# Second product of the expert layers: small matmuls one by one between the large ones, instead of in rows

## The chip, the cores and the metric

The kernel runs on one core of one Trainium2 chip. The metric is the device time of one execution in microseconds, from the first to the last instruction on that core. A run gives one time; the median of three runs of the kernel before is 1733.26 us.

## What is computed

A linear-recurrence attention (4 batches, 8 heads, 768 steps, head size 48) gives x of 3072 rows by 384. Two expert layers follow, each with 8 experts of weights w1 (384 x 1024) and w2 (1024 x 384), all in float32:

```
# layer 1: one expert per row
logits = x @ w_gate + modality_bias[modality_id]
e_idx = argmax(logits);  gate_w = softmax(logits)[e_idx]
for e in range(E):
    mask = e_idx == e
    h = maximum(x[mask] @ w1[e], 0)
    out[mask] = gate_w[mask] * (h @ w2[e])

# layer 2: two experts per row, with noise on the logits
noisy = x @ w_gate + log1p(exp(x @ w_noise)) * noise
top2 = the two largest of noisy;  top2_w = softmax over the two
for e in range(E):
    for k in range(2):
        mask = top2[:, k] == e
        h = maximum(x[mask] @ w1[e], 0)
        out[mask] += top2_w[mask, k] * (h @ w2[e])
```

The logits of the second router are linear in the output of layer 1, so the kernel computes them in layer 1, tile by tile.

## The kernel before

After the attention, `expert_phase` is run twice. It sorts the rows by expert into tiles of 128 rows that each belong to one expert: at most 31 tiles in layer 1 and 55 in layer 2 (`NT`). The five engines then run one loop over the tiles each, and semaphores tie the loops together. The order of the work within a loop is written out by hand. Nothing is scheduled by a planner.

For a tile t the work is:

- POOL gathers the rows into xg (an indirect DMA, L940), up to three tiles ahead. A gather of tile t+3 waits until the transposes of tile t+2 have read xg.
- PE transposes xg into TX (`t_x`, L1020, 3 transposes of 128 x 128). ACT copies TX into xH in the rounded fp32r type (L1133) and DVE computes the rest xL = TX - xH (L1387).
- PE computes the first product in `g_1` (L1033): two halves of 9 matmuls of 128 x 512, from xH and xL against the high and low parts of w1 (WH, WLr). ACT applies the maximum with 0 and writes h (L1143).
- PE transposes h into TH (`t_h`, L1058, 8 transposes in two halves). ACT makes hH (L1138) and DVE hL (L1394).
- PE computes the second product in `g_2` (L1049): 24 matmuls of 128 x 384. DVE scales it by the gate weight into y (L1404 in layer 1; L1407 in layer 2, where the rows already in the output, gathered by POOL into part at L964, are added). POOL scatters y (L972).
- In layer 1 PE also transposes y into TY (`t_y`, L1065, 3 transposes), ACT makes yT (L1147), PE computes the second router's logits into LG (`l_g`, L1073, 3 matmuls, which the trace shows as 6 instructions) and ACT copies them out (L1151).

PE's tile loop interleaves the tiles: while tile t is in its second product, tile t+1 is in its first and tile t+2 is transposed:

```
def tile(t, before, n1, n2):
    if n1: g_1(t + 1)
    if first and before: t_y(t - 1)
    if n2: t_x(t + 2)
    g_2(t, before)
    if first and before: l_g(t - 1, before != "first")
    if n1: t_h(t + 1)
```

(`first` is true in layer 1.) `g_1` and `g_2` each begin with two loads of table entries (the weight slot, and how many weights must have been split), which set registers of PE's queue; then they wait for the data. DVE's loop is, in order, the split of newly loaded weights into WH and WLr (`in_split`, L1377 and L1379, in a few tiles only), xL, y and hL. ACT's is h, xH, yT, hH, logits. Three experts' weights lie in the core at a time. SP loads the next expert's when the last tile of one has ended its second product.

Of the kernel before, what the change touches and what calls it, by code (L numbers as in the profile page):

```python
# [18 lines left out]
NE = 8  # L19
# [8 lines left out]
KD = DM // 128  # L28
KF = F // 128
# [695 lines left out]
def expert_phase(nc, layer, P, cols, L, x_in, WL, WLr, WH, s_w, experts, x_out, modality=None, bias=None,  # L725
# [10 lines left out]
    first = layer == 1  # L736
    NT = NT1 if first else NT2
    K = 1 if first else 2
    NJ = K * N // 128
    with ExitStack() as ctx:  # L740
# [11 lines left out]
        ident = sb("ident", [128, 128])  # L752
# [52 lines left out]
        y = room[:, KF:KF + KD, :].rearrange("p k x -> p (k x)")  # L805
# [5 lines left out]
        TX = pb("TX")  # L811
# [187 lines left out]
        @block.tensor  # L999
        def _(pe):  # L1000
            pe.wait_ge(s_c, 9 if first else 8)
            pe.wait_ge(s_pre, 1)
            flat = ohs[:].rearrange("p c e -> p (c e)")
            pe.matmul(G1[0][0:P, 0:cols * NE], tri[:], flat, start=True, stop=True)
            pe.matmul(G1[1][0:P, 0:cols * NE], ones[:], flat, start=True, stop=True).then_inc(s_cum, 1)
            for k in range(K):
                for n, (c0, c1) in enumerate(GROUPS):
                    pe.wait_ge(s_one, k * len(GROUPS) + n + 1)
                    for c in range(c0, c1):
                        m = pe.matmul(G2[:, 0:2 * NT], lo1[:, c, :], pay[:, c].rearrange("p a t -> p (a t)"),  # L1010
                                      start=(k == 0 and c == 0), stop=(k == K - 1 and c == cols - 1))
                    m.then_inc(s_map, 1)
            pe.wait_ge(s_tab, 1)
            if first:
                pe.wait_ge(s_in, 64)

            def t_x(t):
                pe.wait_ge(s_xg, 16 * t + 16)
                for k in range(KD):
                    m = pe.transpose(TX[:, k * 128:(k + 1) * 128], xg[:, k * 128:(k + 1) * 128], ident[:])  # L1020
                m.then_inc(s_tx, 1)

            def g_1(t):
                slot = pe.value_load(tab[0:1, 0, bass.ds(t, 1)], min_val=0, max_val=RW - 1)
                split = pe.value_load(tab[0:1, 1, bass.ds(t, 1)], min_val=1, max_val=NE)
                pe.wait_ge(s_lo1, split)
                pe.wait_ge(s_xt, t + 1)
                for j in range(2):
                    n = 0
                    for k in range(KD):  # L1030
                        at = slice(k * F + j * 512, k * F + (j + 1) * 512)
                        for x, w in ((xH, WH), (xH, WLr), (xL, WH)):
                            m = pe.matmul(G1[j][:], x[:, k * 128:(k + 1) * 128], w[:, bass.ds(slot, 1), at],  # L1033
                                          start=(n == 0), stop=(n == 3 * KD - 1))
                            n += 1
                    m.then_inc(s_g1, 1)

            def g_2(t, later):
                slot = pe.value_load(tab[0:1, 0, bass.ds(t, 1)], min_val=0, max_val=RW - 1)
                split = pe.value_load(tab[0:1, 1, bass.ds(t, 1)], min_val=1, max_val=NE)  # L1040
                pe.wait_ge(s_lo2, split)
                pe.wait_ge(s_ht, 2 * t + 2)
                if later:
                    pe.wait_ge(s_y, t)
                n = 0
                for k in range(KF):
                    at = slice(W1E + k * DM, W1E + (k + 1) * DM)
                    for x, w in ((hH, WH), (hH, WLr), (hL, WH)):
                        m = pe.matmul(G2[:, 0:DM], x[:, k * 128:(k + 1) * 128], w[:, bass.ds(slot, 1), at],  # L1049
                                      start=(n == 0), stop=(n == 3 * KF - 1))  # L1050
                        n += 1
                m.then_inc(s_g2, 1)

            def t_h(t):
                for j in range(2):
                    pe.wait_ge(s_h, 2 * t + 1 + j)
                    for k in range(4):
                        m = pe.transpose(TH[j][:, k * 128:(k + 1) * 128],  # L1058
                                         h[:, (4 * j + k) * 128:(4 * j + k + 1) * 128], ident[:])
                    m.then_inc(s_th, 1)  # L1060

            def t_y(t):
                pe.wait_ge(s_y, t + 1)
                for k in range(KD):
                    m = pe.transpose(TY[:, k * 128:(k + 1) * 128], y[:, k * 128:(k + 1) * 128], ident[:])  # L1065
                m.then_inc(s_ty, 1)

            def l_g(t, later):
                pe.wait_ge(s_yt, t + 1)
                if later:  # L1070
                    pe.wait_ge(s_le, t)
                for k in range(KD):
                    m = pe.matmul(LG[:, 0:2 * NE], yT[:, k, :], wg2[:, k, :], start=(k == 0), stop=(k == KD - 1))  # L1073
                m.then_inc(s_lg, 1)

            def tile(t, before, n1, n2):

                if n1:
                    g_1(t + 1)
                if first and before:  # L1080
                    t_y(t - 1)
                if n2:
                    t_x(t + 2)
                g_2(t, before)
                if first and before:
                    l_g(t - 1, before != "first")
                if n1:
                    t_h(t + 1)

            t_x(0)  # L1090
            g_1(0)
            t_x(1)
            t_h(0)
            tile(0, False, True, True)
            tile(1, "first", True, True)
            with pe.Fori(2, NT - 2) as t:
                tile(t, True, True, True)
            tile(NT - 2, True, True, False)
            tile(NT - 1, True, False, False)
            if first:  # L1100
                t_y(NT - 1)
                l_g(NT - 1, True)

        @block.scalar
        def _(act):
# [26 lines left out]
                    act.wait_ge(s_g1, 2 * t)  # L1132
                act.activation(xH[:], TX[:, 0:DM], ACT.Copy).then_inc(s_xh, 1)  # L1133

            def h_high(t):
                for j in range(2):
                    act.wait_ge(s_th, 2 * t + 1 + j)
                    act.activation(hH[:, j * 512:(j + 1) * 512], TH[j][:], ACT.Copy).then_inc(s_hh, 1)  # L1138
# [14 lines left out]
            def tile(t, before, n1, n2):  # L1153
                if n1:
                    h_copy(t + 1)
                if n2:
                    x_high(t + 2, True)
                if first and before:
                    y_t(t - 1)
                if n1:  # L1160
                    h_high(t + 1)
                if first and before:
                    logits(t - 1)

            x_high(0, False)
            h_copy(0)
            x_high(1, True)
            h_high(0)
            tile(0, False, True, True)
            with act.Fori(1, NT - 2) as t:  # L1170
                tile(t, True, True, True)
# [260 lines left out]


ACT_AT = {1: 8, 2: 1, 3: 18}


def bass_attention_moe_moe2(nc, q, k, v, a_re, a_im, moe_modality_id, moe_w_gate, moe_modality_bias, moe_w1, moe_w2,
# [45 lines left out]
```

## Time and profile before

| | |
|---|---|
| runs | 1733.26, 1732.32, 1737.77 us; median 1733.26 us |
| the profiled execution: span from first to last instruction (the only time it has) | 1734.8 us |
| PE busy | 1331.4 us, 77% |
| weight loads (PEld) busy | 1220.3 us, 70% |
| DVE, POOL, ACT busy | 827.3, 681.2, 429.7 us |
| second product (L1049), 3 x 688 matmuls | 240.2 + 232.7 + 232.6 us |
| first product (L1033), 3 x 516 matmuls | 213.8 + 205.6 + 205.3 us |
| transposes of h (L1058), 688 | 90.3 us |

The attention lies ahead of about 650 us, layer 1 from about 700 to 1050, the routing of layer 2 up to about 1160, and layer 2 from there to the end. Busy times of matmuls overlap, since one starts before the one before has ended; so starts say more than durations. A row with a releaser in brackets gives the idle time ahead of an instruction and what ended it. "issue" is time for which the profile shows no other cause.

### The profile page before, as it was taken

Reading aid. Unit: us, or ns where it says so; the run is one execution under the profiler, and the core shown is the slowest. Engines: PE = TensorE matmul, PEld = TensorE weight load, DVE = VectorE, ACT = ScalarE, POOL = GpSimd, SP = SyncE. Lnnn points to the kernel's source line nnn. Section 1 sums busy time; section 2 is a strip of 40 time slices with the busy share of each in tenths; the row PEclk is TensorE's granted clock in tenths of the full one; section 3 lists DMA queues with packets and bytes.
Section 4 is the critical chain, followed back from the end, with each engine's and each line's share of the span. In section 5 each row is a group of like instructions: output and inputs, shape, how many; then the busy total and the mean of one; then the engine's idle time right before and its main releaser. Section 6 shows DMA issues by size and latency. Waiting matters only on the chain. (4 is left out here: it accounts for less than half of the span.)

```text
span 1734.8 us, 27809 instructions
## 1 busy us (share of the span) xinstructions
PE 1331.4 (77%) x7697; PEld 1220.3 (70%) x7698; DVE 827.3 (48%) x1313; ACT 429.7 (25%) x819; POOL 681.2 (39%) x1023
## 2 busy tenths in 40 slices
PE   0005799964999932899999981069998999999997
PEld 0004699953999932789999971059887888888896
DVE  7989477989222249242222244972334334242222
ACT  3007222027100030223322223102222222222221
POOL 2768121879000045243333323603344444343332
PEclk9999755559555555899999996579999999999999
DMA  5002472212462230211111024201332323311110
GB/s 221 0 0 89 120 232 54 68 33 86 140 203 69 62 117 0 87 37 37 30 37 37 24 76 143 78 13 55 127 105 78 123 71 102 123 53 58 51 50 6
DMA packets 105782, 134.40 MB, mean 77 GB/s; under 512 B 60630, under 2 KB 82861, under 8 KB 105216
## 3 DMA queue, kind: packets, MB, share of 16 engines
q1 hardware_dynamic: 90208, 95.83, 17.4%
q0 software_dynamic: 15520, 37.89, 6.8%
q8 instruction: 29, 0.48, 0.1%
q14 instruction: 25, 0.20, 0.0%
HBM read 100.66 MB, written 35.78 MB: 79 GB/s over the span
## 5 line engine op out<-in xcount | busy, mean ns | idle before, releaser
L1049 PE MATMUL G<-WH,hH 128*128 x688 | 240.2, 349 | 23.6 <-issue 13.4
L1049 PE MATMUL G<-WH,hL 128*128 x688 | 232.7, 338 | 0.0
L1049 PE MATMUL G<-WLr,hH 128*128 x688 | 232.6, 338 | 0.0
L1033 PE MATMUL G<-WH,xH 128*128 x516 | 213.8, 414 | 16.5 <-DVE WLr L1379 8.4
L1033 PE MATMUL G<-WLr,xH 128*128 x516 | 205.6, 398 | 0.0
L1033 PE MATMUL G<-WH,xL 128*128 x516 | 205.3, 398 | 0.0
L1138 ACT ACTIVATE hH<-TH 128x512 fp32r<-128x512 f32 x172 | 93.5, 596 | 373.7 <-PE TH L1058 373.7
L1387 DVE TENSOR_TENSOR xL<-TX,xH 128x384 fp32r<-128x384 f32 x86 | 47.9, 557 | 268.7 <-ACT xH L1133 264.6
L1143 ACT ACTIVATE room<-G 128x512 f32<-128x512 f32 x172 | 102.9, 598 | 276.8 <-PE G L1033 276.8
L1049 PEld LDWEIGHTS G<-WH,hH 128*128 128x128 f32 x688 | 129.2, 188 | 29.5 <-issue 29.5
L1407 DVE SCALAR_TENSOR_TENSOR room<-G,smap,part 128x384 f32<-128x384 f32 x55 | 34.0, 618 | 211.8 <-DMA part<-out_dram,ixs 115.0
L648 PE MATMUL Y<-V,P 96*96 96x48 f32 x512 | 130.3, 353 | 2.8 <-DMA V<-in_v_dram 2.0
L650 PE MATMUL Y<-Z,QT 96*96 96x48 f32 x512 | 130.1, 353 | 0.0
L1049 PEld LDWEIGHTS G<-WLr,hH 128*128 128x128 f32 x688 | 129.4, 188 | 0.0
L1049 PEld LDWEIGHTS G<-WH,hL 128*128 128x128 f32 x688 | 129.2, 188 | 0.0
L1033 PEld LDWEIGHTS G<-WH,xH 128*128 128x128 f32 x516 | 98.3, 190 | 39.4 <-issue 19.1
L1394 DVE TENSOR_TENSOR hL<-TH,hH 128x512 fp32r<-128x512 f32 x172 | 110.6, 685 | 31.9 <-ACT hH L1138 31.7
L344 POOL TENSOR_TENSOR sq<-X,Gd 96x384 f32<-96x384 f32 x28 | 23.5, 841 | 257.0 <-DVE X L562 257.0
L940 POOL DMA_INDIRECT xg<-x,ixg x86 | 89.0, 1035 | 74.2 <-POOL ixg L937 74.2
L1033 PEld LDWEIGHTS G<-WH,xL 128*128 128x128 f32 x516 | 98.1, 190 | 23.9
L1033 PEld LDWEIGHTS G<-WLr,xH 128*128 128x128 f32 x516 | 98.5, 191 | 19.8
L972 POOL DMA_INDIRECT out_dram<-room,ixs x55 | 56.2, 1022 | 141.4 <-issue 141.4
(235 smaller groups left out, 2588.6 us busy)
## 6 DMA issues: line engine op xcount, KB each, us to landing
WL<-in_moe_w_dram SPq DMA_DIRECT2D x26, 1536.0 KB, 6.7
k_scaled<-stage SPq DMA_DIRECT2D x32, 288.0 KB, 2.1
KN<-k_scaled SPq DMA_DIRECT2D x28, 288.0 KB, 3.7
WL<-in_a_re_dram SPq DMA_DIRECT2D x16, 288.0 KB, 5.0
WL<-in_a_im_dram SPq DMA_DIRECT2D x16, 288.0 KB, 6.0
WL<-in_q_dram SPq DMA_DIRECT2D x2, 2304.0 KB, 10.7
WL<-in_k_dram SPq DMA_DIRECT2D x2, 2304.0 KB, 13.5
V<-in_v_dram SPq DMA_DIRECT2D x32, 144.0 KB, 3.6
```

The costliest lines, as they stand in the source:

```text
L344: g.tensor_tensor(Zd, X[:], Gd[:, bl * H:(bl + 1) * H, c:c + 1].to_broadcast([W2, H, D]), ALU.mult).then_inc(s_zd, 1)
L648: pe.matmul(Y[0:C, h * D:(h + 1) * D], P[:, h // HG, h % HG, :], V[:, g % 2, h, :], start=True, stop=False)
L650: last = pe.matmul(Y[0:C, h * D:(h + 1) * D], QT[:, column(n, h), :], Z[:, bl, h, :], start=False, stop=True)
L940: g.indirect_dma_start(out=xg[:], out_offset=None, in_=x_in, in_offset=bass.IndirectOffsetOnAxis(ap=ixg[:], axis=0), bounds_check=N - 1, o ...
L972: g.indirect_dma_start(out=x_out, out_offset=bass.IndirectOffsetOnAxis(ap=ixs[:], axis=0), in_=y, in_offset=None, bounds_check=N - 1, oob_ ...
L1033: m = pe.matmul(G1[j][:], x[:, k * 128:(k + 1) * 128], w[:, bass.ds(slot, 1), at], start=(n == 0), stop=(n == 3 * KD - 1))
L1049: m = pe.matmul(G2[:, 0:DM], x[:, k * 128:(k + 1) * 128], w[:, bass.ds(slot, 1), at], start=(n == 0), stop=(n == 3 * KF - 1))
L1138: act.activation(hH[:, j * 512:(j + 1) * 512], TH[j][:], ACT.Copy).then_inc(s_hh, 1)
L1143: act.activation(h[:, j * 512:(j + 1) * 512], G1[j][:], ACT.Relu).then_inc(s_h, 1)
L1387: dve.tensor_tensor(xL[:], TX[:, 0:DM], xH[:].bitcast(F32), ALU.subtract).then_inc(s_xt, 1)
L1394: dve.tensor_tensor(hL[:, at], TH[j][:], hH[:, at].bitcast(F32), ALU.subtract).then_inc(s_ht, 1)
L1407: dve.scalar_tensor_tensor(out=y, in0=G2[:, 0:DM], scalar=w, in1=part[:], op0=ALU.mult, op1=ALU.add).then_inc(s_y, 1)
```

## The change

The functions `t_y`, `t_x`, `t_h` and `l_g` are no longer called for a whole tile within the loop. `g_2` is folded into `tile`, and after each of its matmuls but the last a function `between` may put one small operation. The table at the end sets where: transposes of x after matmuls 0 to 2, of y after 3 to 5, of h after 6 to 13, and logit matmuls after 17, 19 and 21. The waits go with the first operation of each kind. The first tile's transposes of h and the last tile's y and logits keep their rows. Since TH of tile t+1 is now ready before the second product of tile t has ended, ACT's `h_high` gets a wait for that end, so that hH isn't overwritten while it is read.

```
+            def between(t, n, before, n1, n2):
+                if n2 and X_AT <= n < X_AT + KD:
+                    k = n - X_AT
+                    if k == 0:
+                        pe.wait_ge(s_xg, 16 * (t + 2) + 16)
+                    m = pe.transpose(TX[:, k * 128:(k + 1) * 128], xg[:, k * 128:(k + 1) * 128], ident[:])
+                    if k == KD - 1:
+                        m.then_inc(s_tx, 1)
...
+                if n1 and H_AT <= n < H_AT + KF:
+                    j, k = divmod(n - H_AT, KF // 2)
+                    if k == 0:
+                        pe.wait_ge(s_h, 2 * (t + 1) + 1 + j)
+                    m = turned_h(j, k)
+                    if k == KF // 2 - 1:
+                        m.then_inc(s_th, 1)
...
-            def g_2(t, later):
+            def tile(t, before, n1, n2):
+                if n1:
+                    g_1(t + 1)
                 slot = pe.value_load(tab[0:1, 0, bass.ds(t, 1)], min_val=0, max_val=RW - 1)
...
+                        if n == 3 * KF - 1:
+                            m.then_inc(s_g2, 1)
+                        else:
+                            between(t, n, before, n1, n2)
                         n += 1
-                m.then_inc(s_g2, 1)
...
-            def h_high(t):
+            def h_high(t, before):
+                if before:
+                    act.wait_ge(s_g2, t)
...
+X_AT, Y_AT, H_AT, LG_AT = 0, 3, 6, (17, 19, 21)
```

PE, in layer 1's loop, from the transposes of x into the second product, before. `room` holds h, y and yT; `tab` is the table of weight slots; `G` is the bank of either product; rows named ISA set registers.

```order
L1020 MATMUL TX<-ident,xg 128x128 [waits s_xg1]
L1020 MATMUL TX<-ident,xg 128x128 x2
L1039 ISA
L1039 TENSOR_LOAD tab
L1039 ISA x2
L1040 ISA
L1040 TENSOR_LOAD tab
L1040 ISA x2
L1042 ISA [waits s_lo21]
L1049 ISA [waits s_y1,s_ht1]
L1049 MATMUL G_1<-WH,hH_5943 128x384
```

The same place in the changed kernel:

```order
L1085 ISA
L1085 TENSOR_LOAD tab
L1085 ISA x2
L1086 ISA
L1086 TENSOR_LOAD tab
L1086 ISA x2
L1088 ISA [waits s_lo21]
L1095 ISA [waits s_y1,s_ht1]
L1095 MATMUL G_1<-WH,hH_5943 128x384
L1054 ISA
L1055 MATMUL TX<-ident,xg 128x128 [waits s_xg1]
```

The transposes of x, with their wait for xg, moved from ahead of the two table loads to behind the first matmul of the second product.

PE, further on in the same second product of the changed kernel, at the transposes of h (TH):

```order
L1095 MATMUL G_1<-WH,hH_5943 128x384
L1068 ISA
L1046 MATMUL TH_1<-ident,room 128x128 [waits s_h1]
L1095 REGISTER_ALU
L1095 MATMUL G_1<-WLr,hH_5943 128x384
L1046 MATMUL TH_1<-ident,room 128x128
L1095 MATMUL G_1<-WH,hL_5944 128x384
L1046 MATMUL TH_1<-ident,room 128x128
```

Before, eight of these stood in one row behind the last matmul of the second product; now one stands behind each of eight matmuls of it.

ACT, in layer 1's loop of the changed kernel, from xH to the logits' copy:

```order
L1158 ISA [waits s_tx1]
L1159 ACTIVATE xH<-TX 128x384 [waits s_g11]
L1175 ACTIVATE room<-TY 128x384 [waits s_ty1]
L1166 ACTIVATE hH_5943<-TH_1 128x512 [waits s_th1,s_g21]
L1166 ACTIVATE hH_5943<-TH_1 128x512 [waits s_th1]
L1179 ISA [waits s_lg1]
L1179 ACTIVATE L<-LG 128x16
```

ACT's order is as before. New is the wait s_g21, the end of the second product, on the first half of hH.

## Rows read from the trace of the kernel before

**Rows 1.** The profile's page, its first line.

```profile
span 1734.8 us, 27809 instructions
```

**Rows 2.** Stretches: length, busy us of PE, PEld, DVE, ACT, POOL, then granted clock.

```profile
1625.00:1650.00 25.00, 25.00 (x137) 22.53 (x136) 6.09 (x11) 6.91 (x13) 9.39 (x14) 1.00 0.14 44
1250.00:1275.00 25.00, 22.43 (x117) 19.15 (x116) 15.78 (x14) 6.04 (x11) 14.01 (x11) 1.00 0.15 52
```

**Rows 3.** Timeline of a layer-2 tile: start, duration, engine, line, operation, count.

```profile
1413.22 0.49 PE L1020 MATMUL TX<-ident,xg 128*128 128x128 f32 x3
...
1413.44 0.19 PEld L1049 LDWEIGHTS G<-WH,hH 128*128 128x128 f32 x1
...
1413.72 0.34 PE L1049 MATMUL G<-WLr,hH 128*128 x1
...
1417.60 0.34 PE L1049 MATMUL G<-WH,hL 128*128 x1
1417.77 1.04 PE L1058 MATMUL TH<-ident,room 128*128 128x128 f32 x8
...
1418.88 0.40 PE L1033 MATMUL G<-WLr,xH 128*128 x1
...
1422.62 0.39 PE L1033 MATMUL G<-WH,xL 128*128 x1
1422.85 0.49 PE L1020 MATMUL TX<-ident,xg 128*128 128x128 f32 x3
```

**Rows 4.** Timeline of a layer-1 tile: logits and the transposes behind them.

```profile
838.21 0.74 PE L1073 MATMUL LG<-wg,room 128*128 128x16 f32 x6
...
838.79 0.31 PE L1058 MATMUL TH<-ident,room 128*128 128x128 f32 x1
```

**Rows 5.** Instructions of lines L1033, L1049 and L1058: duration ns min/median/max.

```profile
L1033 PE MATMUL G<-WLr,xH x516: 387/394/628, 702.9 to 1714.3; 128*128 x172
...
L1049 PE MATMUL G<-WLr,hH x688: 331/337/343, 716.0 to 1725.8; 128*128 x172
...
L1058 PEld LDWEIGHTS TH<-ident,room x688: 137/141/224, 709.0 to 1719.6; 128*128 128x128 f32 x172
L1058 PE MATMUL TH<-ident,room x688: 270/272/328, 709.1 to 1719.7; 128*128 128x128 f32 x172
```

**Rows 6.** Waits over the whole span: us in total, times, longest.

```profile
DVE room L1407 <- DMA part<-out_dram,ixs: 115.0, 26, 7.4
...
PEld G L1049 <- issue: 29.5, 25, 2.0
...
PE G L1033 <- DVE WLr L1379: 8.4, 1, 8.4
```

**Rows 7.** Timeline of tiles that wait, with idle time and its releaser.

```profile
1042.15 0.44 PE L1049 MATMUL G<-WH,hH 128*128 x1 [1.48 <-DVE hL L1394]
...
1240.48 0.62 DVE L1407 SCALAR_TENSOR_TENSOR room<-G,smap,part 128x384 f32<-128x384 f32 x1 [7.11 <-DMA part<-out_dram,ixs]
...
1258.34 0.55 DVE L1387 TENSOR_TENSOR xL<-TX,xH 128x384 fp32r<-128x384 f32 x1
...
1262.10 1.28 DVE L1394 TENSOR_TENSOR hL<-TH,hH 128x512 fp32r<-128x512 f32 x2
...
1263.54 0.31 PEld L1020 LDWEIGHTS TX<-ident,xg 128*128 128x128 f32 x3 [0.47 <-DMA xg<-x,ixg]
...
1273.19 1.28 DVE L1394 TENSOR_TENSOR hL<-TH,hH 128x512 fp32r<-128x512 f32 x2
...
1570.49 0.43 PE L1049 MATMUL G<-WH,hH 128*128 x1 [0.80 <-issue]
```

**Rows 8.** The chain that ended last, in order of time, in the same zone.

```profile
1259.04 4.46 PE G L1033 x18
1264.09 1.42 issue
...
1280.91 0.87 PE TH L1058 x8
```

More of the change, by code:

```diff
@@ L1036, in g_1, with t_h_first, turned_h @@
                     m.then_inc(s_g1, 1)
-            def g_2(t, later):
+            def t_h_first(t):
+                for j in range(2):
+                    pe.wait_ge(s_h, 2 * t + 1 + j)
+                    for k in range(4):
+                        m = turned_h(j, k)
+                    m.then_inc(s_th, 1)
+            def turned_h(j, k):
+                return pe.transpose(TH[j][:, k * 128:(k + 1) * 128],
+                                    h[:, (4 * j + k) * 128:(4 * j + k + 1) * 128], ident[:])
+            def between(t, n, before, n1, n2):
[6 more added lines that the diff above has]
+                        m.then_inc(s_tx, 1)
+                if first and before and Y_AT <= n < Y_AT + KD:
+                    k = n - Y_AT
+                    if k == 0:
+                        pe.wait_ge(s_y, t)
+                    m = pe.transpose(TY[:, k * 128:(k + 1) * 128], y[:, k * 128:(k + 1) * 128], ident[:])
+                    if k == KD - 1:
+                        m.then_inc(s_ty, 1)
+                if n1 and H_AT <= n < H_AT + KF:
+                    j, k = divmod(n - H_AT, KF // 2)
+                    if k == 0:
+                        pe.wait_ge(s_h, 2 * (t + 1) + 1 + j)
+                    m = turned_h(j, k)
+                    if k == KF // 2 - 1:
+                        m.then_inc(s_th, 1)
+                if first and before and n in LG_AT:
+                    k = LG_AT.index(n)
+                    if k == 0:
+                        pe.wait_ge(s_yt, t)
+                        if before != "first":
+                            pe.wait_ge(s_le, t - 1)
+                    m = pe.matmul(LG[:, 0:2 * NE], yT[:, k, :], wg2[:, k, :], start=(k == 0), stop=(k == KD - 1))
+                    if k == KD - 1:
+                        m.then_inc(s_lg, 1)
+            def tile(t, before, n1, n2):
+                if n1:
+                    g_1(t + 1)
                 slot = pe.value_load(tab[0:1, 0, bass.ds(t, 1)], min_val=0, max_val=RW - 1)
@@ L1042, in g_2 @@
                 pe.wait_ge(s_ht, 2 * t + 2)
-                if later:
+                if before:
                     pe.wait_ge(s_y, t)
@@ L1050, in g_2 @@
                                       start=(n == 0), stop=(n == 3 * KF - 1))
+                        if n == 3 * KF - 1:
+                            m.then_inc(s_g2, 1)
+                        else:
+                            between(t, n, before, n1, n2)
                         n += 1
-                m.then_inc(s_g2, 1)
[L1054 to L1060, printed above, removed]
             def t_y(t):
@@ L1066, in t_y, with l_g @@
                 m.then_inc(s_ty, 1)
-            def l_g(t, later):
+            def l_g(t):
                 pe.wait_ge(s_yt, t + 1)
-                if later:
-                    pe.wait_ge(s_le, t)
+                pe.wait_ge(s_le, t)
                 for k in range(KD):
@@ L1074, in l_g @@
                 m.then_inc(s_lg, 1)
[L1076 to L1088, printed above, removed]
             t_x(0)
@@ L1092, in _ @@
             t_x(1)
-            t_h(0)
+            t_h_first(0)
             tile(0, False, True, True)
@@ L1101, in _ @@
                 t_y(NT - 1)
-                l_g(NT - 1, True)
+                l_g(NT - 1)
         @block.scalar
@@ L1133, in x_high @@
                 act.activation(xH[:], TX[:, 0:DM], ACT.Copy).then_inc(s_xh, 1)
-            def h_high(t):
+            def h_high(t, before):
+                if before:
+                    act.wait_ge(s_g2, t)
                 for j in range(2):
@@ L1160, in tile @@
                 if n1:
-                    h_high(t + 1)
+                    h_high(t + 1, True)
                 if first and before:
@@ L1167, in _ @@
             x_high(1, True)
-            h_high(0)
+            h_high(0, False)
             tile(0, False, True, True)
```

## The prediction

> **What bounds the kernel now.** I read the page first. The span is 1734.8 us [rows 1]. I then split the span by stretches of 25 us. In the two expert layers most stretches show PE busy for the whole 25.00 us at a granted clock of 1.00, which is the 2.4 GHz level. Where experts are exchanged, PE drops to 22.43 us and DVE rises to 15.78 us [rows 2]. So PE sets the pace of a tile. Any gain must come from PE time per tile, or from the few tiles in which PE waits.
>
> One tile of layer 2 in order of time [rows 3] runs from TX at 1413.22 to the next TX at 1422.85, which is 9.63 us. The rows of transposes in it are TX (3 from 1413.22) and TH (8 from 1417.77). Matmuls of the second product (G2) start every (1417.60 - 1413.72) / 22 = 0.176 us, those of the first (G1) every (1422.62 - 1418.88) / 16 = 0.234 us. The TH row costs 1418.88 - 1417.77 - 0.234 = 0.88 us, 0.110 each. The TX row costs 1413.72 - 1413.22 - 0.176 = 0.32 us, 0.108 each. The sum 24 x 0.176 + 18 x 0.234 + 11 x 0.11 = 9.65 closes: no gap is left in the tile (0.02 is rounding). In layer 1, TY adds three transposes, and the logits take six instructions in 0.58 us (838.21 to 838.79 [rows 4]).
>
> **Part 1, the transposes leave their rows.** Every transpose and logit matmul stays, so the question is what a lone transpose costs between two large matmuls. Both of its edges are in the trace [rows 3]. The first of a row comes 0.23 us after the last G1 matmul (1422.62 to 1422.85), that matmul's own spacing, so nothing is added before it. After the last of a row (about 1413.44, two steps of 0.11 after 1413.22) the G2 matmul really streams at 1413.72 - 0.176 = 1413.544, thus 0.104 us later. A lone transpose is those two edges: 0.104 to 0.11, as in the row. The durations agree [rows 5]: 512 columns show 394 ns, 384 columns 337, a transpose 272. With 57 ns per 128 columns the transpose weighs as about 238 columns, some 106 ns, so its own stream fills the 0.11. (Ends are modelled there, so this is support and not proof.) I take **0** for the 8 x 84 TH, 3 x 82 TX and 3 x 30 TY moved: 1008 transposes.
>
> The bounds are these. If the 0.11 were a weight load and a lone transpose hid it, it would cost only the 57 ns of 128 columns: 1008 x 0.053 = 53 us less. If each change of kind exposed the longer weight load of a large matmul (0.19 us [rows 3] against 0.14 [rows 5]), it would add 0.05 x 1008 = 50 us. I stay at 0 because the two edges are measured and neither end is.
>
> The Trainium skill (page "TensorE: Matmul & The Clock Gate", section "Part 2: What happens when you issue a matmul") states that PE pulls the next weight load ahead under a running matmul. Taken alone this rule would let the loads of lone transposes vanish and give the 53 us. In this trace the load after a row (1413.44) starts when the last transpose does, and not before [rows 3], so it cannot be pulled any further ahead.
>
> The logits come in pairs now, each one load pair after a large matmul: 0.21 a pair by the 0.104 edge, 0.63 a tile against 0.58: +0.05 x 30 = **+1.5 us**.
>
> **Part 2, the end of G2 moves against its tile.** TX, TH (and TY, logits) now lie inside G2, so its last matmul comes 0.88 us later in a layer-2 tile, and about 1.5 us later in layer 1, while the tile's length stays. From there hang DVE's y, the scatter and the part gather; and ACT's hH now waits for that same end, where it waited for TH. From the end of G2 to the next G2 there were 0.88 + 4.19 + 0.33 = 5.4 us; now there are 4.19. In that time y (0.62), hH and hL (1.28) need about 2.2 us. So an undisturbed tile hides this: **0**. The cover that is gone is 1.2 us a tile, and that matters where y is late.
>
> **Part 3, the tiles that wait.** DVE waits 115.0 us for part in 26 tiles, up to 7.4 us at a time; 29.5 us in 25 waits before G2 are put to issue [rows 6]. There are five such zones in layer 2, all alike; I work the one at 1240 to 1282 [rows 7, 8]. Two things delay G2 there. First, y waits for part. Second, TX waits for xg until 1263.54, and then PE shows 1.42 us of issue ahead of G2, from 1264.09 to 1265.51. The two loads of the tile's table entries stand behind the TX wait on PE's queue. In the new order they stand ahead of that wait, so this bubble goes. Next late is hL.
>
> The zone, new: y and all that hangs on it start 0.88 later (first y 1240.48, now 1241.36). xL then ends at 1259.77, G1 starts at 1259.9 (before 1259.04) and ends at 1264.1. hL ends at 1263.38 + 0.88 = 1264.26, so G2 starts at 1264.6 (before 1265.6). It ends with its transposes at 1270.05. xL is ready at 1270.8, G1 runs from 1270.95 to 1275.14, hL holds G2 to 1275.7, and it ends at 1281.1. Before, the same point (TH done, the row at 1280.91 and 0.87) was 1281.8. So the bubbles give back about 1.5 and the later y takes 0.9: 0.6 us a zone, give or take 0.2. Five zones, at 0.64: **-3.2**. Three lone waits are of the xg kind without a late y, one at 1570.49 [rows 7] and two early in layer 1: 0.8 us of idle at that row, taken three times: **-2.4**.
>
> **Part 4, the ends of the layers.** Near the end of layer 1, PE waits 8.40 us for DVE's WLr, which stands behind hL on DVE [rows 6]; hL comes 0.6 us later. In the last tile G2 waits for hL until 1042.15 [rows 7], and TY used that wait; now hH starts only after G2's end: +0.5. TY and one logit group move inside the last G2: 0.33 + 0.62 = +0.95, and y and the last TY follow. Together **+2.0**. At the end of layer 2 the last hL comes **+0.4** later.
>
> **Sum:** 0 + 1.5 - 3.2 - 2.4 + 2.0 + 0.4 = -1.7 us. The profiled span is 1.5 us above the median of the three runs (1733.26). The sum is a difference, so I carry it to the median: **1731.6 us**. A difference under 0.3% (5.2 us) can't be told from none.
>
> **The rivals.**
>
> *A lone transpose is cheaper* (0.053 us hidden each): 1733.3 - 53 = 1680 us. For it: only rows were ever run, never a lone one. Against it: the 0.104 edge and the 106 ns stream. Chance 0.09.
>
> *The waits shrink by more than I worked out.* The waits before G2 put to issue are 29.5 us [rows 6]. If the order of the gathers or of DVE's splits falls out better too, a third more could go, some 10 us: about 1722 us. Chance 0.16.
>
> *Lost slack, the other side: slower.* y later than about 2.0 us after G2's end (4.19 less 2.2) now stops PE; before it took 3.2 us. If the bubble does not go but comes back inside G2, since a late xg stops PE after the first matmul with the load queue run dry, each zone loses 1.2 for the cover and 0.9 for the later y. With six places, 12.6 us; with +3.9 from the ends and logits and no give-back: about 1750 us; half of the 12.6 gives 1743. It decides wherever xg lands after G2's first matmul. For it: at 1263.54 xg lands later than G1 ends. Against it: hL is as late there. Chance 0.18.
>
> *Changes of kind cost* (0.05 us each): 1733 + 50 = 1783 us. Against it: no edge shows it. Chance 0.04.
>
> *The change doesn't do what it says*: the listing of the order shows the transposes alone between matmuls, so this gets nothing.
>
> **How the numbers follow.** My forecast has 0.53; its own range is 1726 to 1738. The chance of a gain over 0.3%: 0.09, plus 0.13 of the shrinking waits, plus 0.03 of my own lower edge: 0.25. Slower: 0.15 of the lost slack, 0.04, and 0.03 of my upper edge: 0.22. The rest, 0.53, is no difference. The range from 1714 to 1750 holds the forecast, the shrunken waits and the lost slack, and leaves out the two prices of a lone transpose (0.13) and a little beyond.
>
> **What would show it.** In the changed profile a layer-2 tile should still take 9.63 us and a layer-1 tile 10.6, and a large G2 matmul after a lone transpose should start 0.28 us after the one before, at a granted clock of 1.00. The 1.0 to 1.4 us issue gaps between TX and G2 should be gone, and G2 should be released by hL in the zones. I am wrong if the undisturbed tile changes by over 0.05 us (then the price of a lone transpose was wrong: 84 tiles make 4 us of it), or if the wait for part or hL grows by over 1 us a zone.

## The result, and the profile after

The changed kernel takes 1745.92 us (median of 1741.76, 1750.13, 1746.32 and 1745.52). The kernel before, run beside it, takes 1734.45 us. The recorded ratio of the runs is 1.0076 [1.0050, 1.0102]; the two medians lie 11.5 us, or 0.66%, apart. So the changed kernel is slower, inside the range of the prediction and on the other side of its forecast.

The first line of the page and the stretches that answer to [rows 1, 2], with three short ones added (length, busy us of PE, PEld, DVE, ACT, POOL, granted clock):

```profile
span 1740.0 us, 27893 instructions
```

```profile
1625.00:1650.00 25.00, 25.00 (x136) 22.27 (x135) 6.55 (x11) 7.23 (x13) 8.98 (x12) 1.00 0.17 51
1250.00:1275.00 25.00, 23.64 (x130) 21.01 (x129) 14.95 (x12) 5.93 (x11) 14.57 (x12) 0.98 0.15 47
1245.00:1250.00 5.00, 3.57 (x16) 3.29 (x17) 1.83 (x4) 0.49 (x1) 1.42 (x3) 0.75 0.10 39
1040.00:1045.00 5.00, 4.87 (x16) 4.63 (x17) 0.00 (x0) 0.49 (x1) 1.80 (x4) 0.50 0.02 1
1726.00:1730.00 4.00, 4.00 (x17) 4.00 (x17) 0.00 (x0) 0.00 (x0) 1.22 (x2) 0.65 0.02 0
```

The undisturbed stretch at 1625 is as it was. New are the last three stretches, in which PE works at a granted clock of 0.50 to 0.75, thus partly or wholly at 1.2 GHz instead of 2.4. In the kernel before the granted clock of 1040 to 1045 and of 1721 to 1726, the ends of the two layers, is 1.00.

A layer-2 tile of the changed kernel, in order of time (start, duration, operation), answers to [rows 3]:

```profile
1602.33 0.34 PE L1095 MATMUL G<-WH,hH 128*128 x1
...
1602.54 0.42 PE L1095 MATMUL G<-WLr,hH 128*128 x1
1602.80 0.27 PE L1055 MATMUL TX<-ident,xg 128*128 128x128 f32 x1
1602.82 0.42 PE L1095 MATMUL G<-WH,hL 128*128 x1
...
1607.43 0.34 PE L1095 MATMUL G<-WLr,hH 128*128 x1
1607.61 0.34 PE L1095 MATMUL G<-WH,hL 128*128 x1
...
1611.97 0.34 PE L1095 MATMUL G<-WH,hH 128*128 x1
```

From 1602.33 to 1611.97 are 9.64 us (before 9.63). With a transpose between them, two large matmuls start 1602.82 - 1602.54 = 0.28 us apart, without one 1607.61 - 1607.43 = 0.18. The price of a single transpose is 0.10 to 0.11 us, the same as in a row.

The waits that answer to [rows 6] (us in total, times, longest):

```profile
DVE room L1435 <- DMA part<-out_dram,ixs: 95.2, 19, 8.9
...
PEld G L1095 <- issue: 25.1, 14, 3.9
PE G L1095 <- DVE hL L1422: 19.9, 9, 3.5
...
PE G L1033 <- DVE WLr L1407: 8.8, 1, 8.8
```

DVE waits less for part, and the longest waits are longer. PE's own wait for hL was 10.1 us in 8 times, at most 1.8 us, and is now 19.9 us in 9, at most 3.5:

```profile
PE G L1049 <- DVE hL L1394: 10.1, 8, 1.8
```

That was the row of the kernel before. The starts of the first matmul of each first product give the time by part (us). The attention ahead of them is the same code; the first of these starts is 702.28 in the profiled execution of the kernel before and 692.47 in this one (691.5 to 702.3 over all kernels here), which is why the two spans differ by 5.2 us only, and the expert layers by 15.0. The last row of the table ends with the last matmul.

| Part of the expert layers | before | after |
|---|---|---|
| first tile of layer 1 | 18.53 | 18.91 |
| tiles 2 to 4 | 32.41 | 32.97 |
| tile 5 (DVE splits an expert's weights) | 12.21 | 16.38 |
| tiles 6 to 28 | 243.84 | 245.48 |
| tile 29 (waits for WLr) | 19.25 | 19.65 |
| last tile of layer 1, and routing of layer 2 | 132.63 | 136.95 |
| first tile of layer 2 | 17.83 | 19.19 |
| five zones of four tiles that wait | 222.18 | 223.04 |
| the lone wait in layer 2 | 10.70 | 10.15 |
| 31 undisturbed tiles | 298.60 | 298.64 |
| last tile of layer 2 | 15.84 | 17.65 |
| sum | 1024.02 | 1039.01 |

The first tiles of the layers vary by 1.3 and 1.4 us among all kernels below, with no visible tie to the edits; the other rows are the result. Three lines make 10.3 of the 15.0 us: tile 5, the end of layer 1 and the end of layer 2 (+4.2, +4.3, +1.8). The zones, which were to pay for the rest, gave nothing.

In a zone of the changed kernel (timeline, idle time and releaser in brackets), against 1.12 us of idle at 1242.67 in the kernel before:

```profile
1246.43 0.44 PE L1095 MATMUL G<-WH,hH 128*128 x1 [2.31 <-DVE hL L1422]
...
1248.61 0.67 PE L1095 MATMUL G<-WLr,hH 128*128 x1
1249.14 0.67 PE L1095 MATMUL G<-WH,hL 128*128 x1
```

After 2.31 us of idle the second product starts at the full level, falls to the lower one about a microsecond later, and then two matmuls with a transpose between them start 0.53 us apart instead of 0.28. The ends of the layers show the same:

```profile
1040.13 0.68 PE L1095 MATMUL G<-WH,hH 128*128 x1 [2.25 <-DVE hL L1422]
...
1725.51 0.68 PE L1095 MATMUL G<-WH,hH 128*128 x1 [2.25 <-DVE hL L1422]
```

In the kernel before, the idle was 1.48 us at the first of these places [rows 7], and at the second:

```profile
1721.82 0.44 PE L1049 MATMUL G<-WH,hH 128*128 x1 [1.81 <-DVE hL L1394]
```

### The profile page after: what moved, and what is told of

The parts are those of the page before. It is cut to its first block and busy times, and to the rows that moved or that the text cites. A ratio compares the mean times of both kernels' runs of the same rounds, so it can differ in the third digit from the quotient of the medians.

```text
span 1740.0 us, 27893 instructions
## 1 busy us (share of the span) xinstructions
PE 1330.7 (76%) x7697; PEld 1208.5 (69%) x7698; DVE 821.8 (47%) x1313; ACT 438.1 (25%) x819; POOL 689.6 (40%) x1023
## 5 line engine op out<-in xcount | busy, mean ns | idle before, releaser
L1095 PE MATMUL G<-WH,hH 128*128 x688 | 263.9, 384 | 20.1 <-DVE hL L1422 19.9
L1095 PE MATMUL G<-WH,hL 128*128 x688 | 270.3, 393 | 0.0
L1095 PE MATMUL G<-WLr,hH 128*128 x688 | 270.1, 393 | 0.0
L1033 PE MATMUL G<-WH,xH 128*128 x516 | 207.7, 403 | 20.8 <-DVE xL L1415 12.0
L1033 PE MATMUL G<-WLr,xH 128*128 x516 | 206.2, 400 | 0.0
L1033 PE MATMUL G<-WH,xL 128*128 x516 | 205.9, 399 | 0.0
L1046 PE MATMUL TH<-ident,room 128*128 128x128 f32 x688 | 187.2, 275 | 0.0
L1095 PEld LDWEIGHTS G<-WH,hH 128*128 128x128 f32 x688 | 132.7, 193 | 33.1 <-issue 25.1
L1033 PEld LDWEIGHTS G<-WH,xH 128*128 128x128 f32 x516 | 98.6, 191 | 44.3 <-issue 24.3
L1033 PEld LDWEIGHTS G<-WH,xL 128*128 128x128 f32 x516 | 98.4, 191 | 24.1
L1033 PEld LDWEIGHTS G<-WLr,xH 128*128 128x128 f32 x516 | 98.6, 191 | 20.3
```

The costliest lines, as they stand in the source:

```text
L1046: return pe.transpose(TH[j][:, k * 128:(k + 1) * 128], h[:, (4 * j + k) * 128:(4 * j + k + 1) * 128], ident[:])
```

## The theory and its rivals

Theory: with the small operations inside the second product, PE has no work of its own left while y, hH and hL are made. Each wait for hL grows by about the cover that left (0.88 us for the row of h): from 1.0 to 1.8 us to 1.9 to 2.3 us, and to 3.4 and 3.5 us in two zones where part came later as well (see E7). Behind such an idle the granted clock falls, and the matmuls that follow run at half speed. Rivals: the single operations themselves cost; a late xg now stops PE inside the second product; the longer idle costs in proportion, whatever the clock. The runs below test them. Each ratio is to the kernel before, run beside it on the same chip.

| Kernel | ratio, 95% interval | mean zone (us) | tile 5 | end of layer 1 | last tile of layer 2 |
|---|---|---|---|---|---|
| before | 1 | 44.44 | 12.21 | 132.63 | 15.84 |
| changed | 1.0076 [1.0050, 1.0102] | 44.61 | 16.38 | 136.95 | 17.65 |
| E1, h in a row | 1.0013 [0.9994, 1.0032] | 43.42 | 15.87 | 136.71 | 15.82 |
| E2, only h single | 1.0088 [1.0058, 1.0117] | 45.26 | 18.55 | 132.76 | 17.73 |
| E3, only x single | 0.9961 [0.9942, 0.9981] | 43.36 | 12.52 | 133.82 | 15.82 |
| E4, idle filled | 1.0038 [1.0017, 1.0059] | 44.59 | 16.38 | 134.30 | 16.19 |
| E5, loads first | 0.9962 [0.9948, 0.9977] | 43.09 | 11.57 | 134.62 | 15.83 |
| E6, split waits | 1.0058 [1.0038, 1.0078] | 44.53 | 14.94 | 137.04 | 17.69 |
| E7, half of h single | 1.0033 [1.0013, 1.0053] | 43.69 | 15.83 | 135.81 | 17.38 |
| E8, changed, hL ahead of y | 1.0131 [1.0093, 1.0169] | 45.51 | 17.69 | 138.16 | 16.77 |
| E9, E5, hL ahead of y | 1.0019 [1.0001, 1.0038] | 43.84 | 14.38 | 135.49 | 16.41 |

(Where a zone begins a tile earlier, that tile's time over 9.63 us is counted in. The end of layer 1 holds the routing, too.)

## E1: the transposes of h back in a row

```
-                if n1 and H_AT <= n < H_AT + KF:
+                if False and n1 and H_AT <= n < H_AT + KF:
...
                         n += 1
+                if n1:
+                    t_h_first(t + 1)
...
-                if before:
-                    act.wait_ge(s_g2, t)
```

> The changed kernel with the transposes of h back in a row behind the second product (and without ACT's wait for that product's end); x, y and the logits stay single. Theory (cover and clock): the row of h is work that PE has left while y, hH and hL are made; with it back the idle ahead of the second product falls from 2.1 to 2.3 us to about 1.3 us, the granted clock stays at 1.00 behind it, and the table loads stay ahead of the wait for xg. So four zones of layer 2 and one tile of layer 1 win back 1.7 to 4 us each and the layers' ends some 4 us: 1731 us, from 1727 to 1736 (the changed kernel 1746). Rival 'single operations cost': 8 x 84 of the 1008 transposes leave, the 3 x 112 and the logits stay, so about a third to a half of the 11.5 us remains: 1738 to 1740. Rival 'a late xg inside the second product stops PE': nothing of that changes, so 1744 to 1747.

Measured: 1.0013, which is 0.6% below the changed kernel. In layer 2 the theory holds: the idle of the first zone is 1.22 us again and the stretch behind it has a granted clock of 1.00.

```profile
1245.15 0.44 PE L1095 MATMUL G<-WH,hH 128*128 x1 [1.22 <-DVE hL L1422]
```

```profile
1244.00:1248.00 4.00, 2.85 (x17) 2.81 (x18) 1.55 (x3) 1.05 (x2) 1.20 (x2) 1.00 0.12 49
1041.00:1046.00 5.00, 4.87 (x20) 4.75 (x21) 0.00 (x0) 0.49 (x1) 1.36 (x3) 0.66 0.02 1
```

A zone takes 43.42 us, 1.19 less than in the changed kernel and 1.02 less than before, and the last tile of layer 2 is 15.82 again. "Single operations cost" falls, since 336 single transposes and the logits stay and an undisturbed tile is 9.63 us. But my figure of 1731 us was too low: tile 5 and the end of layer 1 win back only 0.5 and 0.2 us. The lower line is that end: idle of 1.81 us, then a clock of 0.66. In layer 1 the row of y and that of the logits were cover as well, and they are still single here. Another part of that row is no cover at all: behind the 8.4 us in which PE waits for WLr, 14 matmuls of the last first product run at the lower level in E1, 7 in the changed kernel and 6 in the kernel before, so that it takes 6.83, 5.50 and 5.36 us from its first start to its last. Over all kernels that number goes from 6 to 14, with no visible tie to the edits, so the column for the end of layer 1 carries up to 1.5 us of this. Which row covers which wait is what E2 and E3 show.

## E2: only the transposes of h single

```
-                if n2 and X_AT <= n < X_AT + KD:
+                if False and n2 and X_AT <= n < X_AT + KD:
...
+                if first and before:
+                    t_y(t - 1)
+                if n2:
+                    t_x(t + 2)
                 slot = pe.value_load(tab[0:1, 0, bass.ds(t, 1)], min_val=0, max_val=RW - 1)
...
+                if first and before:
+                    l_g(t - 1, before != "first")
```

> Only the transposes of h stand single (with ACT's wait for the second product's end); x and y in rows ahead of the second product, the logits in a row behind it. Theory (cover and clock): the cover is still gone in layer 2, so the idle of 2.1 to 2.3 us and the fall of the granted clock stay there; the bubble between the transposes of x and the second product (1.0 to 1.4 us of issue before) comes back; in layer 1 the logits' row gives 0.58 us of cover back: 1744 to 1750 us. Rival 'single operations cost': 1740 to 1743. Rival 'a late xg inside the second product': xg's wait is ahead of it again, so 1733 to 1737.

Measured: 1.0088, as slow as the changed kernel or slower; both rivals are off. Single transposes of h alone carry the loss. The end of layer 1 is 132.76 us, as before, with y's row in the wait. But in the zones I was wrong on how it costs:

```profile
1239.76 0.55 PE L1020 MATMUL TX<-ident,xg 128*128 128x128 f32 x3 [0.66 <-DMA xg<-x,ixg]
1241.61 0.44 PE L1099 MATMUL G<-WH,hH 128*128 x1 [1.30 <-DVE hL L1429]
```

```profile
1241.00:1246.00 5.00, 4.39 (x28) 4.28 (x29) 0.76 (x2) 0.00 (x0) 2.35 (x4) 1.00 0.10 39
```

The row of x cuts the idle into 0.66 and 1.30 us, and the clock holds, here and in four of the five zones. The zone is 0.8 us longer than before all the same. The bubble behind x is in both kernels, and in the four zones without a fall the zone is no shorter than in the one with it (44.80 us), so these 0.8 us are the lost cover as time. It can cost in two ways, then: as time, and as a clock that falls where the idle is in one piece.

## E3: only the transposes of x single

```
-                if first and before and Y_AT <= n < Y_AT + KD:
+                if False and first and before and Y_AT <= n < Y_AT + KD:
...
-                if n1 and H_AT <= n < H_AT + KF:
+                if False and n1 and H_AT <= n < H_AT + KF:
...
-                if first and before and n in LG_AT:
+                if False and first and before and n in LG_AT:
```

(y, the logits and h have their rows as in the kernel before, and ACT has no wait for s_g2.)

> Only the transposes of x stand single; y, h and logits in rows as before. Theory (cover and clock): the end of the second product stands only 0.33 us later against its tile and 8 to 11 transposes still cover, so no clock falls; the bubble goes as in Part 3: 1728 to 1733 us, a little below the kernel before. Rival 'a late xg inside the second product stops PE': 1740 to 1748. Rival 'single operations cost': 1735 to 1737.

Measured: 0.9961, 0.4% faster than the kernel before. Zones take 43.36 us, tile 5 12.52, and the end of layer 2 is as before. That of layer 1 is 1.2 us longer: its last second product is as before, but 13 matmuls of the first product behind the wait for WLr run at the lower level, where it was 6. "A late xg inside the second product stops PE" falls as the cause of the loss: x stands there in this kernel, PE waits for it twice, 1.1 us in all, and the kernel is faster. One part of the change is a gain.

## E4: the idle ahead of the last second products filled

```
+                if not n1:
+                    for _ in range(12):
+                        pe.matmul(TX[:, 0:384], xH[:, 0:128], xH[:, 0:384], start=True, stop=True)
                 slot = pe.value_load(tab[0:1, 0, bass.ds(t, 1)], min_val=0, max_val=RW - 1)
```

> The changed kernel, with 12 more matmuls of 128x384 that no one reads on PE ahead of the last tile's second product in each layer, in time that PE otherwise waits for hL (2.25 us). It adds work and leaves nothing out. Theory (the idle lets the clock fall): the granted clock stays at 1.00 there, so the last second product takes about 5.3 us in layer 1 (7.8 in the changed kernel) and 4.3 us in layer 2 (5.9): some 4 us less than the changed kernel, 1740 to 1744. Rival 'the clock falls for another reason, or the slow matmuls are not due to the idle': no gain, 1746 to 1750, durations of 0.68 us stay.

```profile
1045.57 2.25 PE L1087 MATMUL TX<-xH 128*128 128x384 f32 x12
...
1047.98 0.43 PE L1098 MATMUL G<-WH,hH 128*128 x1 [0.16 <-issue]
```

```profile
1048.00:1053.00 5.00, 5.00 (x32) 4.94 (x33) 0.00 (x0) 0.49 (x1) 1.65 (x4) 1.00 0.01 1
1730.00:1734.00 4.00, 3.86 (x22) 3.63 (x21) 0.15 (x1) 0.00 (x0) 1.93 (x3) 1.00 0.01 0
```

This is the strongest evidence that the idle makes the clock fall. PE does 2.25 us of useless work in the same wait, the granted clock of what follows is 1.00 instead of 0.50 and 0.65, and the last tiles win 2.65 and 1.46 us, 4.1 together, as expected. Both ends held here; without the filling both fell in the changed kernel and in E6, which has the same order there. The time fell by 0.0038 of 1734, some 6.6 us; the difference of 2.5 us is within the two intervals.

## E5: the table loads ahead of the rows, and nothing else

```
                 if n1:
                     g_1(t + 1)
+                slot = pe.value_load(tab[0:1, 0, bass.ds(t, 1)], min_val=0, max_val=RW - 1)
+                split = pe.value_load(tab[0:1, 1, bass.ds(t, 1)], min_val=1, max_val=NE)
                 if first and before:
                     t_y(t - 1)
                 if n2:
                     t_x(t + 2)
-                g_2(t, before)
+                g_2(t, before, slot, split)
```

> The kernel before, all rows as they were; only the two table loads of the second product stand ahead of the rows of y and x, not behind the wait for xg. Theory: what the kernel with only x single gained (0.39% against the kernel before) is this bubble alone, 1.0 to 1.4 us of issue a time, and not the single transposes: the zones of layer 2 fall from 44.4 to about 43 us each, the ratio to the kernel before is 0.995 to 0.998. Rival 'x gains because its transposes stand behind the first matmul of the second product, where a late xg holds less': nothing changes here, 0.999 to 1.001.

Measured: 0.9962, the same as E3, with every transpose in its row. A zone takes 43.09 us (-1.35). The waits of PE and its loads ahead of the second product:

```profile
PEld G L1047 <- issue: 9.1, 8, 2.0
PE G L1047 <- DVE hL L1394: 5.8, 6, 1.8
PE G L1047 <- issue: 1.5, 1, 1.5
```

Before they were 29.5 us of issue for the loads [rows 6] and, for PE, 13.4 in 16 times:

```profile
PE G L1049 <- issue: 13.4, 16, 1.5
```

So all that the change gained is the bubble of Part 3, and two table loads put ahead of a wait fetch it. No transpose needs to be single for it. The end of layer 1 is 2.0 us longer than before all the same: the clock fell there behind 1.49 us of idle, and the last second product takes 5.69 us from first start to last instead of 4.16. E5 and E3 are the versions that beat both kernels.

## E6: DVE's split waits for POOL's two copies

Tile 5 lost 4.2 us, and E1 and E2 did not mend it. There xg lands late. POOL and DVE in the changed kernel, in order of time:

```profile
738.24 1.76 DVE L1405 CAST WH<-WL  x1 [2.25 <-issue]
738.47 1.57 POOL L948 COPY ixs<-idx 128x1 uint32 x1 [1.77 <-DMA x<-room,ixs]
...
745.57 3.36 DVE L1407 TENSOR_TENSOR WLr<-WL,WH  x1
745.65 3.31 POOL L937 COPY ixg<-idx 128x1 uint32 x1
...
749.83 1.01 POOL L940 DMA_INDIRECT xg<-x,ixg  x1 [0.86 <-DVE room L1432]
...
753.00 0.47 PE L1055 MATMUL TX<-ident,xg 128*128 128x128 f32 x1 [1.77 <-DMA xg<-x,ixg]
```

And in the kernel before:

```profile
745.90 0.18 POOL L948 COPY ixs<-idx 128x1 uint32 x1 [1.79 <-DMA x<-room,ixs]
...
746.43 1.76 DVE L1377 CAST WH<-WL  x1 [2.09 <-issue]
...
752.49 2.12 POOL L940 DMA_INDIRECT xg<-x,ixg  x1 [0.86 <-POOL ixg L937]
```

POOL's copy of 128 indices takes 0.18 us where it starts 0.53 us ahead of DVE's cast, and 1.57 where it starts 0.23 us behind it: it then ends with the cast (738.24 + 1.76 = 740.00). From there POOL's steps fall into DVE's later ones, the copy for xg takes 3.31 us and ends with the second split (748.93), and the gather starts 11.6 us behind the first cast instead of 6.1. The other kernels divide the same way: in E3, E5 and E6 the copy starts 0.5 to 0.6 us ahead of the cast and the gather 6.1 us behind it, in E1, E2, E4 and E7 the copy starts 0.07 to 0.25 us behind and the gather 11.6. Why the copy comes late is inferred: y is later by the operations that moved into the second product, the scatter of y lands later, and the copy loses the race by a quarter of a microsecond. The Trainium skill (page "SBUF — State Buffer", section "SBUF: two separate sides") states that DVE, in its two-port modes or with two inputs in SBUF, and GpSimd lock one port pair against each other, and that the one that comes second is blocked for the whole instruction of the other. The ends of these copies agree (740.04 and 748.96 beside DVE's 740.00 and 748.93).

```
+                    if first and part == 0:
+                        dve.wait_ge(s_nc, t)
                     dve.tensor_copy(WH[:, at, of], WL[:, at, of]).then_inc(high, 1)
```

> The changed kernel; in layer 1 DVE's split of a newly loaded expert first waits until POOL has made its two small copies of that tile (some 0.5 us). Theory (y comes later, so POOL's copy starts 0.23 us after DVE's split instead of 0.53 us ahead of it and is held until the split's steps end, and the gather of xg starts some 5 us late): the copy takes 0.18 us again, xg lands ahead of its transposes, the tile takes 13 us in place of 16.4, and the ratio falls from 1.0076 to about 1.0055. Rival 'xg is late for another reason (its gather is slow, or its turn comes later)': the tile stays at 16 us or more, 1.007 to 1.009.

```profile
739.97 0.18 POOL L948 COPY ixs<-idx 128x1 uint32 x1 [1.78 <-DMA x<-room,ixs]
...
740.56 1.76 DVE L1407 CAST WH<-WL  x1 [3.07 <-POOL NZ L952]
...
746.61 2.12 POOL L940 DMA_INDIRECT xg<-x,ixg  x1 [0.86 <-POOL ixg L937]
...
753.12 0.44 PE L1095 MATMUL G<-WH,hH 128*128 x1 [2.35 <-DVE hL L1424]
```

The copy takes 0.18 us, the gather starts 6.05 us behind the cast, and PE no longer waits for xg. That part of the theory holds. The tile, though, takes 14.94 us, not 13, since hL is still 2.35 us late and the clock falls behind it (0.57 from 753 to 757). By E6, then, the 4.2 us are about 1.4 of late xg and 2.7 of longer idle and clock; how much of the 2.7 is the clock was not tested. The later split costs 1.1 us at tile 29, where PE waits for WLr. Net that is nearly nothing; the ratio of 1.0058 can't be told from 1.0076.

## E7: half of h single, half in a row

```
-                if n1 and H_AT <= n < H_AT + KF:
+                if n1 and H_AT <= n < H_AT + KF // 2:
...
+                if n1:
+                    pe.wait_ge(s_h, 2 * (t + 1) + 2)
+                    for k in range(4):
+                        m = turned_h(1, k)
+                    m.then_inc(s_th, 1)
```

> The changed kernel with only the first four transposes of h single; the other four stand in a row behind the second product (ACT's wait for that end stays). Theory (the fall of the clock is what costs, and it comes only with the longer idle): the idle ahead of the second product in the zones is about 1.8 us, between the 1.2 us of the kernel with the row and the 2.3 us of the changed one; where the clock holds, a zone takes 43 to 44 us and the time lies at the kernel with h in a row (ratio 1.001 to 1.003). Rival 'the cover is paid in proportion': half of the way, 1.004 to 1.005, with no fall of the clock, or with falls in some zones.

Measured: 1.0033, between the two theories' figures, so the time alone decides nothing. The trace does more: in the zones the idle is 1.51 to 2.33 us, and the clock fell behind two of five.

```profile
1241.75 0.44 PE L1095 MATMUL G<-WH,hH 128*128 x1 [1.96 <-DVE hL L1427]
...
1304.41 0.44 PE L1095 MATMUL G<-WH,hH 128*128 x1 [1.83 <-DVE hL L1427]
...
1716.34 0.44 PE L1095 MATMUL G<-WH,hH 128*128 x1 [1.81 <-DVE hL L1427]
```

The first and the third are followed by the lower level, the second is not. A zone is 43.51 and 43.87 us with the fall, 43.37 to 44.03 without. A zone's fall is given back here: its later tiles are paced by part and not by PE.

What a fall costs in a zone can be read from the 15 zones of the changed kernel, E4 and E6, which have the same order in layer 2. Ten with a fall take 44.96 us on average, five without 43.81. Most of that is not the clock's price. From the issue of the scatter that part waits for to the start of the y that needs part, it is 12.80 us on average in the ten and 11.93 in the five, and all of this lies ahead of the fall. In four of the ten the scatter alone took 6.5 to 6.7 us to land, in the other eleven 4.6 to 5.6; why is open. The long wait of DVE in the changed kernel, and the one at the same place of a zone without a fall (E4):

```profile
1373.76 0.62 DVE L1435 SCALAR_TENSOR_TENSOR room<-G,smap,part 128x384 f32<-128x384 f32 x1 [8.89 <-DMA part<-out_dram,ixs]
```

```profile
1312.68 0.62 DVE L1438 SCALAR_TENSOR_TENSOR room<-G,smap,part 128x384 f32<-128x384 f32 x1 [7.28 <-DMA part<-out_dram,ixs]
```

Less that time, a zone takes 31.8 to 32.0 us in eight zones with a fall and in all five without, and 32.9 in the two with the longest idles (3.88 and 4.03 us, with 12 matmuls of the second product at the lower level instead of 7 to 9). So a fall is hidden in most zones and goes with about 1 us in two. By the same measure E1 stands at 31.1 and the changed kernel at 32.0: of the 1.19 us that a zone lost by h being single, 0.87 are cover and 0.32 are a part that came later. E2 against the kernel before gives 0.83 for the same cover. So in the zones the third rival holds: the longer idle costs as time, and the clock adds little. At the ends of the layers it is the clock that costs (E4).

## E8 and E9: hL ahead of y on DVE

A try at the other end of the wait: the changed kernel (E8) and E5 (E9), with one swap on DVE.

```
-                y_(t, before)
                 if n1:
                     h_t(t + 1)
+                y_(t, before)
```

> The changed kernel with one edit on DVE: hL of tile t+1 is made ahead of y of tile t, not behind it. Theory (the idle ahead of the second product is y and hL one after the other behind a late part; the longer idle is what lets the clock fall): in the zones only y stands between part and the second product, the idle falls by the 1.28 us of hL to about 1.0 us, the clock holds, a zone takes 43 us or less (44.6 in the changed kernel), at the layers' ends the idle falls by y's 0.6 us to 1.6 us: 1.000 to 1.004. Rival 'y comes later by some 2 us in each tile, and with it the scatter and the gathers behind it, so the zones grow': 1.008 to 1.02.

> The kernel before with the table loads ahead of the rows (0.996 alone) and hL ahead of y on DVE. Same theory: the waits ahead of the second product lose up to 1.28 us each, some 10 of them: 0.990 to 0.995. Rival 'the later y (hL waits for the row of h, some 2.5 us) delays scatter and gathers': 0.998 to 1.01.

Both rivals won: 1.0131 and 1.0019, which is 0.55% worse than the changed kernel and 0.57% worse than E5. The wait for hL is gone as expected, but y, the scatter behind it and the gathers behind that come later, and PE waits for xg instead:

```profile
1364.15 0.48 PE L1055 MATMUL TX<-ident,xg 128*128 128x128 f32 x1 [2.12 <-DMA xg<-x,ixg]
1364.28 0.67 PE L1095 MATMUL G<-WLr,hH 128*128 x1
```

I had priced the wait that shrinks and not the chain that gets longer: y, scatter, part and xg are one loop over DVE and POOL, and y is its head. The clock falls behind an idle for xg as it does behind one for hL, but not always: in E8 it held twice behind 2.25 us for xg, and behind the longest wait for y ahead of the last second product:

```profile
1730.40 0.44 PE L1095 MATMUL G<-WH,hH 128*128 x1 [2.81 <-DVE room L1435]
1730.68 0.34 PE L1095 MATMUL G<-WLr,hH 128*128 x1
```

## Why the prediction was wrong, point by point

**Part 1 (a lone transpose costs 0, logits +1.5): right.** An undisturbed layer-2 tile went from 9.63 to 9.64 us, a layer-1 tile from 10.60 to 10.67 (245.48 against 243.84 over 23 tiles, +1.64). Both bounds of 50 us are excluded, and the rule of early weight loads that would have given 53 us did not show.

**Part 2 ("So an undisturbed tile hides this: 0. The cover that is gone is 1.2 us a tile, and that matters where y is late"): this is the step that failed.** The undisturbed tiles did hide it. Where y is late, Parts 3 and 4 charged the lost cover as time, and as time it was sized well. What the sum put at nothing is what the longer idle does to the clock: every second product that waited was taken at the full level. The cover was what kept the idle short. Behind the longer idle the granted clock fell at both ends of the layers, where it cost 4.2 us, in tile 5, and in four of five zones, where it cost next to nothing.

**Part 3 (zones -3.2, lone waits -2.4): the gain was real, the balance was not.** The bubbles were sized well (1.5 us a zone; E5 alone gives 1.35), and so was the later y (0.9 a zone; E1 and E2 give 0.87 and 0.83). What stood nowhere is that part itself came 0.46 us later a zone (12.60 us behind the scatter's issue instead of 12.14). Five zones came out at +0.9. The lone waits were sized too high: E5 gains 0.41 us on the one in layer 2 and 0.58 over tiles 2 to 4, where 0.8 stood for each. In the changed kernel the one in layer 2 gained 0.55 us; of those early in layer 1 nothing was left (+0.6 over tiles 2 to 4), since PE now waits 0.76 us for xg inside the second product there. The prediction's own sign of being wrong, a wait for hL that grows by over 1 us a zone, came true in three zones (1.2, 2.1 and 2.3 us).

**Not in the sum at all: tile 5, +4.2.** I looked at y's lateness for PE and for part, and not for POOL's copies, which share their moment with DVE's split.

**Part 4 (ends +2.0 and +0.4): right but for the clock.** The wait for WLr grew by 0.4 us (0.6 predicted). At the end of layer 1 the wait for the last second product grew by 0.5 us, and that product went from 4.16 us (first start to last) to 7.86; with the idle filled it takes 5.16 (E4). So 0.5 for the wait and 1.0 for the moved operations stood in the sum (1.45), and 2.7 for the clock did not. At the end of layer 2 the same reading gives 0.4 for the moved operations (0.4 predicted) and 1.5 for the clock (5.63 us, and 4.15 in E4).

Forecast and table lie 16.7 us apart. Of this the clock at the ends makes 4.2, tile 5 4.2, the zones 4.1, the lone waits 2.4, and the first tiles of the layers, which vary, 1.7.

**The rivals.** "Lost slack" gave 1743 to 1750 us and had 0.18; the time fell there, but by luck, not by its mechanism. It wanted the bubble to come back inside the second product behind a late xg; that happened twice, in tiles of layer 1 (0.76 us, and 1.77 in tile 5), and E3 has x in the same place for a gain. Elsewhere the lateness was hL's.

## What to carry to other kernels

Small work that stands between two waits of the busiest engine is not overhead while it covers a wait: before moving it into a dense stretch, list the waits that it covers and add it to each. Then look at what stands behind the wait. Where the work behind it is the last of its chain, as at the ends of these layers, a fall of the clock costs its full price (2.7 and 1.5 us here), and something kept in the gap can save it (E4); where the next tiles wait for something else anyway, as in the zones, it is mostly hidden. And when a change seems to gain, find the one line that does: here two table loads ahead of a wait gave the whole gain (E5) without the loss.

## What the runs showed of the hardware that was not expected

- The clock falls behind short idles. In layer 2, over all kernels but E8 and E9, 13 of 13 waits of PE for hL of 2.08 us or more were followed by matmuls at the lower level, 4 of 15 from 1.81 to 2.05 us, and of the shorter ones only one (in E2, 1.27 us, with 0.38 us of idle and a row of transposes just ahead of it). In E8 and E9, where PE waits for xg or y instead, only 2 of 6 such waits were: the clock held behind 2.25 us twice and 2.81 us in E8, and behind 2.38 us in E9. It is no sharp line: the 1.81 us ahead of the last second product went both ways (E7 against the kernel before, E1, E3 and E5), and at the end of layer 1 it fell behind 1.49 us in E5 and held behind 1.48 and 1.49 in the kernel before and E3. What decides stays open.
- A copy of 128 numbers on POOL took 0.18 us where it started 0.53 us ahead of a cast on DVE, and 1.57 us where it started 0.23 us behind it. E6 brought back the 0.18.
- A single transpose between two matmuls of 384 columns costs what it costs in a row, 0.11 us, at the full clock.
